# Full-array matmuls for the Z stages of a chunked delta-rule scan, and one transfer for values and keys

## What was changed

The two heads of a pair go through the Z stages in one matmul over the full array, with a block-diagonal 128x128 operand, instead of two matmuls of 64x64. For that the two halves of each chunk's 64 tokens change places within every head (keys, values and beta, not the queries), so that the cross block lies in the first half's rows and the cross term and the end of Z need 96 of the 128 rows. The order in a step of the loop is new on all three engines: Z is opened for the next group before this one's end, products go beside m alone (a second one of a step behind it), and q moves to y and the state. Values and keys lie side by side in one input; for quads 0 to 3 they are still loaded in two transfers, from quad 4 on in one.

```diff
...
-        cross = late.take(8 * PAIRS * H2).rearrange("p (g q i) -> p g q i", g=8, q=PAIRS)
+        cross = late.take(8 * PAIRS * WIDE).rearrange("p (g q i) -> p g q i", g=8, q=PAIRS)
-        inv_diag = common.take(8 * PAIRS * H2).rearrange("p (g q i) -> p g q i", g=8, q=PAIRS)
+        inv_diag = common.take(8 * PAIRS * P).rearrange("p (g q i) -> p g q i", g=8, q=PAIRS)
...
@@ -209,6 +214,10 @@
         def rows_of(head, count=H2):
 
             return slice(H2 * head, H2 * head + count)
+
+        def first_half(head):
+
+            return slice(H2 * head + BL, H2 * head + H2)
 
         def keys_of(h):
 
...
@@ -266,14 +275,13 @@
                     sp.wait_ge(ys_done, 4 * h + 4 - RING)
                 if h in (6, 7):
                     sp.wait_ge(np_done, 4 * h - 12)
-                sp.dma_start(ring(h)[:, :, :, D:D2].rearrange("r g p d -> r (g p) d"),
-                             k_in[:, QP * h:QP * h + QP, :]).then_inc(k_loaded[h % (RING // 4)], 16)
+                first = 0 if h >= TOGETHER else D
+                sp.dma_start(ring(h)[:, :, :, first:D2].rearrange("r g p d -> r (g p) d"),
+                             vk_in[:, QP * h:QP * h + QP, first:D2]).then_inc(k_loaded[h % (RING // 4)], 16)
 
             def load_v(h):
-                if h >= RING // 4:
-                    sp.wait_ge(ys_done, 4 * h + 4 - RING)
                 sp.dma_start(ring(h)[:, :, :, 0:D].rearrange("r g p d -> r (g p) d"),
-                             v_in[:, QP * h:QP * h + QP, :]).then_inc(v_loaded[h % (RING // 4)], 16)
+                             vk_in[:, QP * h:QP * h + QP, 0:D]).then_inc(v_loaded[h], 16)
 
             def load_kq(h):
                 sp.wait_ge(np_done, 4 * h - (12 if h in (4, 5) else 4))
...
@@ -404,9 +412,8 @@
                         load_inverse(h)
                 if n == 4 * 8 - 26:
                     load_k(8)
-                for h in range(3, QUADS):
-                    if n == 4 * h - 10:
-                        load_v(h)
+                if n == 2:
+                    load_v(3)
                 if n == min(W_LOADS):
                     ff.load_ab(sp)
                 for i in W_LOADS.get(n, ()):
...
@@ -534,44 +543,28 @@
                 if n >= 2:
                     pe.wait_ge(z_ready, n - 1)
                 for p in range(PAIRS):
-                    for e in range(2):
-                        own = rows_of(e)
-                        mm = pe.matmul(ps_z[n % 2][own, p, :], inv_diag[own, n % 8, p, :], group(n)[own, p, 0:D2],
-                                       start=(p == 0), stop=False, skip_group_check=True)
+                    mm = pe.matmul(ps_z[n % 2][:, p, :], inv_diag[:, n % 8, p, :], group(n)[:, p, 0:D2],
+                                   start=(p == 0), stop=False, skip_group_check=True)
                 mm.then_inc(z_open, 1)
 
-            def cross_z(n, g):
+            def cross_z(n):
 
                 pe.wait_ge(z_first_ready, n + 1)
                 if n > 0:
                     pe.wait_ge(cross_ready, n)
-                if g is not None:
-                    products_ready(g)
                 for p in range(PAIRS):
-                    for e in range(2):
-                        own = rows_of(e)
-                        mm = pe.matmul(ps_c[own, p, :], cross[own, n % 8, p, :], z_first[own, p, :], start=True, stop=True)
-                    if p == PAIRS - 1:
-                        mm.then_inc(cross_done, 1)
-                    if g is not None:
-                        products(g, p)
-
-            def end_z(n, g):
+                    mm = pe.matmul(ps_c[0:WIDE, p, :], cross[:, n % 8, p, :], z_first[:, p, :], start=True, stop=True)
+                mm.then_inc(cross_done, 1)
+
+            def end_z(n):
 
                 pe.wait_ge(cross_ready, n + 1)
-                if g is not None:
-                    products_ready(g)
                 for p in range(PAIRS):
-                    for e in range(2):
-                        own = rows_of(e)
-                        mm = pe.matmul(ps_z[n % 2][own, p, :], inv_diag[own, n % 8, p, :], z_cross[own, p, :],
-                                       start=False, stop=(p == PAIRS - 1), skip_group_check=True)
-                    if p == PAIRS - 1:
-                        mm.then_inc(z_done, 1)
-                    if g is not None:
-                        products(g, p)
-
-            def m_and_q(n):
+                    mm = pe.matmul(ps_z[n % 2][0:WIDE, p, :], inv_diag[0:WIDE, n % 8, p, 0:WIDE], z_cross[0:WIDE, p, :],
+                                   start=False, stop=(p == PAIRS - 1), skip_group_check=True)
+                mm.then_inc(z_done, 1)
+
+            def m_and_products(n, new):
 
                 pe.wait_ge(z_ready, n + 1)
                 if n < UPFRONT:
@@ -580,8 +573,8 @@
                     pe.wait_ge(p_ready, n - UPFRONT + 1)
                 if n > 0:
                     pe.wait_ge(m_ready, n)
-                if n > 0:
-                    pe.wait_ge(y_ready, n)
+                for g in new[0:1]:
+                    products_ready(g)
                 for p in range(PAIRS):
                     for e in range(2):
                         own = rows_of(e)
@@ -589,11 +582,12 @@
                                        start=True, stop=True)
                     if p == PAIRS - 1:
                         mm.then_inc(m_done, 1)
-                    for e in range(2):
-                        own = rows_of(e)
-                        pe.matmul(ps_y[rows_of(1 - e), p, :], z_all[own, n % 2, p, 0:H2],
-                                  group(n)[own, p, D2:D2 + C], start=(p == 0), stop=(n % CHUNKS == 0),
-                                  skip_group_check=True)
+                    for g in new[0:1]:
+                        products(g, p)
+                for g in new[1:]:
+                    products_ready(g)
+                    for p in range(PAIRS):
+                        products(g, p)
 
             def y_and_state(n):
 
@@ -601,23 +595,30 @@
                 pe.wait_ge(m_ready, n + 1)
                 if states_before(n) > 0:
                     pe.wait_ge(s_ready, states_before(n))
+                if n > 0:
+                    pe.wait_ge(y_ready, n)
                 for p in range(PAIRS):
                     if has_next(n):
                         for e in range(2):
                             own = rows_of(e)
-                            mm = pe.matmul(ps_s[own, p, :], group(n)[own, p, D:D + H2], z_all[own, n % 2, p, 0:D],
-                                           start=(p == 0), stop=not has_old, skip_group_check=True)
+                            pe.matmul(ps_s[own, p, :], group(n)[own, p, D:D + H2], z_all[own, n % 2, p, 0:D],
+                                      start=(p == 0), stop=not has_old, skip_group_check=True)
+                    for e in range(2):
+                        own = rows_of(e)
+                        mm = pe.matmul(ps_y[rows_of(1 - e), p, :], z_all[own, n % 2, p, 0:H2],
+                                       group(n)[own, p, D2:D2 + C], start=(p == 0), stop=not has_old,
+                                       skip_group_check=True)
+                    if has_old and has_next(n):
+                        for e in range(2):
+                            feats = rows_of(e, D)
+                            pe.matmul(ps_s[rows_of(e), p, :], mq[feats, n % 2, p, 0:H2],
+                                      state[feats, (n + 1) % 2, p, 0:D], start=False, stop=True,
+                                      skip_group_check=True)
                     if has_old:
                         for e in range(2):
                             feats = rows_of(e, D)
                             mm = pe.matmul(ps_y[rows_of(1 - e), p, :], state[feats, (n + 1) % 2, p, :],
                                            mq[feats, n % 2, p, D:D + C], start=False, stop=True, skip_group_check=True)
-                    if has_old and has_next(n):
-                        for e in range(2):
-                            feats = rows_of(e, D)
-                            mm = pe.matmul(ps_s[rows_of(e), p, :], mq[feats, n % 2, p, 0:H2],
-                                           state[feats, (n + 1) % 2, p, 0:D], start=False, stop=True,
-                                           skip_group_check=True)
                 mm.then_inc(ys_done, 1)
 
             def stay_warm():
@@ -643,29 +644,29 @@
             warm(1, 3 * C)
             pe.wait_ge(const_ready, CONSTS)
             pe.wait_ge(p_copied, UPFRONT)
+            start_z(0)
+            stay_warm()
             for n in range(LAST_MM):
+                if 1 <= n <= GROUPS:
+                    end_z(n - 1)
                 if n < GROUPS:
-                    start_z(n)
+                    cross_z(n)
+                if n < GROUPS - 1:
+                    start_z(n + 1)
                 if n == 0:
                     stay_warm()
+                if n == GROUPS + 1:
+                    ff.up(pe, 2)
```

(103 more changed lines are left out.)

13 lines of the change are left out of this document (5 added, 8 removed).

## The program it belongs to

```python
k_n = k / (np.linalg.norm(k, axis=-1, keepdims=True) + 1e-06)
for t in range(S):
    kt, vt, bt = (k_n[:, :, t], v[:, :, t], beta[:, :, t, None])
    y[:, :, t] = np.einsum('bhd,bhde->bhe', q[:, :, t], state)
    v_old = np.einsum('bhde,bhd->bhe', state, kt)
    state = state + bt[:, :, :, None] * np.einsum('bhd,bhe->bhde', kt, vt - v_old)
x = y.transpose(0, 2, 1, 3).reshape(B * S, H * D)
h = x @ w_in                     # layer 1: g = P(h) / Q(h), a ratio of polynomials
x = g @ w_out
h = x @ w_in2                    # layer 2: g = relu(h) ** 2
x = g @ w_out2
```

## Where the time went without the edit

| | |
|---|---|
| time, median of 3 runs | 1102.09 us (1099.27 to 1104.61) |
| time of the profiled execution | 1104.39 us |
| its span in the profile | 1102.7 us |
| TensorE matmul busy | 1029.9 us (93%) |
| TensorE weight load busy | 869.4 us (79%) |
| VectorE busy | 664.5 us (60%) |
| ScalarE busy | 594.0 us (54%) |
| GpSimd busy | 465.3 us (42%) |
| DMA packets | 177,816, of them 139,456 under 512 B; 77.27 MB |
| mean granted TensorE clock | 0.977 of full speed |

### Its profile

How to read it: one execution, slowest core, us unless ns; L and a number is a source line. 1 busy time by engine, 2 the same in 40 slices (tenths; PEclk the granted TensorE clock), 3 DMA queues, 4 the chain that set the end, 5 groups by cost and what they waited for, 6 DMA issues and landing times.

```text
span 1102.7 us, 25705 instructions
## 1 busy us (share of the span) xinstructions
PE 1029.9 (93%) x10186; PEld 869.4 (79%) x10186; DVE 664.5 (60%) x1124; ACT 594.0 (54%) x1160; POOL 465.3 (42%) x737
## 2 busy tenths in 40 slices
PE   9677677788889999999999999999999999999998
PEld 7376676688878888888888888888888888888887
DVE  5985586234459988797878879854343433333332
ACT  3653444334569787777877788653333323333322
POOL 4284804783059887778777878300000000000000
PEclk9898889899999999999999999999999999999999
DMA  9978787567522010100101011140101001010000
GB/s 215 203 159 172 161 184 157 116 139 196 127 66 72 15 58 1 58 1 1 59 1 58 1 58 59 42 129 1 58 1 32 26 1 58 1 58 1 3 28 29
DMA packets 177816, 77.27 MB, mean 70 GB/s; under 512 B 139456, under 2 KB 165184, under 8 KB 176576
## 3 DMA queue, kind: packets, MB, share of 16 engines
q1 hardware_dynamic: 167712, 70.90, 25.9%
q10 hardware_dynamic: 9984, 4.72, 1.7%
HBM read 54.63 MB, written 20.71 MB: 68 GB/s over the span
## 4 chain that ended last, share of the span: by engine, by line
PE 82%; issue 4%; POOL 4%; DVE 3%; DMA 3%; SPq 2%; ACT 1%; ACTq 0%; POOLq 0%; DVEq 0%
PE ps L1178 11%; PE ps L1180 11%; PE ps L1179 11%; PE ps L1164 11%; PE ps L1166 11%; PE ps L1165 11%; PE ps L588 3%; PE ps L553 2%; PE ps L539 2%; PE ps L567 2%; POOL shared L452 2%; POOL scan_x L445 1%; PE ps L608 1%; PE ps L493 1%; PE ps L618 1%
## 5 line engine op out<-in xcount | busy, mean ns | idle before, releaser
L1164 PE MATMUL ps<-x_split,weights 128*128 128x512 f32 x576 | 224.9, 390 | 2.7 <-DVE g_lo L1325 2.2
L1178 PE MATMUL ps<-g_hi,weights 128*128 128x512 f32 x576 | 224.2, 389 | 0.1
L1165 PE MATMUL ps<-x_split,weights 128*128 128x512 f32 x576 | 224.1, 389 | 0.0
L1166 PE MATMUL ps<-x_split,weights 128*128 128x512 f32 x576 | 224.1, 389 | 0.0
L1180 PE MATMUL ps<-g_hi,weights 128*128 128x512 f32 x576 | 224.1, 389 | 0.0
L1179 PE MATMUL ps<-g_lo,weights 128*128 128x512 f32 x576 | 224.1, 389 | 0.0
L1335 DVE TENSOR_TENSOR common<-common 128x512 f32<-128x512 f32 x96 | 66.3, 691 | 135.4 <-ACT common L1237 133.8
L1243 ACT ACTIVATE g_hi<-common 128x512 fp32r<-128x512 f32 x96 | 60.7, 633 | 142.1 <-PE ps L1180 137.6
L1164 PEld LDWEIGHTS ps<-x_split,weights 128*128 128x128 f32 x576 | 108.1, 188 | 26.4 <-DVE g_lo L1325 3.3
L1406 POOL TENSOR_TENSOR common<-common,g_hi 128x512 f32<-128x512 f32 x96 | 124.5, 1297 | 9.0 <-DVE g_hi L1313 9.0
L1399 POOL TENSOR_TENSOR common<-common 128x512 f32<-128x512 f32 x96 | 124.3, 1295 | 8.2 <-POOL common L1392 0.2
(11 more groups left out here) (117 smaller groups left out, 1917.3 us busy)
## 6 DMA issues: line engine op xcount, KB each, us to landing
scan_late<-kq_in SPq DMA_DIRECT2D x10, 896.0 KB, 7.3
shared<-w_in SPq DMA_DIRECT2D x32, 192.0 KB, 2.6
shared<-w_out SPq DMA_DIRECT2D x32, 192.0 KB, 3.2
scan_late<-q_in SPq DMA_DIRECT2D x12, 448.0 KB, 4.8
x_first<-y_t ACTq DMA_DIRECT2D x48, 96.0 KB, 3.5
shared<-x_first SPq DMA_DIRECT2D x6, 768.0 KB, 5.9
x_second<-shared SPq DMA_DIRECT2D x6, 768.0 KB, 4.2
shared<-x_second SPq DMA_DIRECT2D x6, 768.0 KB, 5.9
```

What stands on the lines that cost most here:

```text
L1164: pe.matmul(bank(n), lo, x_hi[:, slot, k, :], start=(k == 0), stop=False)
L1165: pe.matmul(bank(n), hi, x_lo[:, slot, k, :], start=False, stop=False)
L1166: mm = pe.matmul(bank(n), hi, x_hi[:, slot, k, :], start=False, stop=(k == KT - 1))
L1178: pe.matmul(ps_y[m], lo, g_hi[:, d, :], start=(f == 0), stop=False)
```

## On the chip

Change in run time: +4.7%.

The changed kernel took 1152.95 us (median of 4, 1146.94 to 1157.63), the kernel before 1100.74 us (median of 4): 1.0466 times as long, 95% interval 1.0407 to 1.0524. That is 52 us more, where 1095 us had been forecast, and above the range. The span of the profiled execution is 1152.7 us, against 1102.7 us before. Where some runs of a kernel were more than 1.5% above its fastest run, the times and ratios here are of the others.

A forecast was written before the change was run, and what follows sets the result against it. TensorE and its instruction supply were taken to bound most scan steps. 1102 - 9 (late steps) - 3 (joined transfers) + 3 (second product) + 2 (VectorE wait not absorbed) gave 1095 us, range 1083 to 1112.

The forecast's parts named there:

- The feed-forward is untouched, so only the scan can move.: Feed-forward from about 330 us: keeps TensorE busy without a gap, left alone by the change; time moves only in the scan before.
- The instruction supply gives about 27 records per us: Late scan steps: 104 instead of 128 matmul records shorten a step from 4.7 to about 4.3 us, 9 us in 24.
- The gaps shrink with the records and take up the longer work.: Scan steps of 4.7 us, phases about 3.8 us: the rest, gaps for nothing shown, is set by the record rate.
- TensorE's own work rises from 3.8 to 4.2 us a step: Scan step on TensorE: opening Z 0.86 instead of 0.66 us, other Z phases near 0.68 us, moved query matmuls perhaps 0.3 us.
- Scaling Z comes behind six inversion operations: Ten steps with VectorE's inversion: opening the next Z waits 1 to 1.5 us each, 12 us, 10 of them absorbed.
- A second product in steps 2 to 8 no longer hides beside Z: Scan steps 2 to 8: a second product loses its cover beside Z, which costs 3 us.
- Joined transfers give 3 us.: Crowded stage of the transfers: joining them spares 16,384 packets, worth about 3 us.
- The strongest way to the other side: Scan: gaps fixed, 0.4 us more TensorE work per step stays, VectorE wait adds 12 us; about 1112 us; chance of slower 0.29.

## Review

### Why the prediction was wrong

The main cause of the 52 us is VectorE's order together with the earlier opening of Z. In the changed kernel TensorE ends Z of one group, does one cross term of about 0.7 us, and then opens Z of the group after next in the same PSUM bank, so it has to wait for VectorE to scale the ended one. On VectorE that scaling stands behind whatever was put after the effective query of the step before: six inversion operations in steps 12 to 21, the take of a mid group in steps 3 to 9, sums, value scaling, weight splits. TensorE waited 57.3 us in 35 places for it, up to 5.1 us each. With the scaling moved ahead of that work, the weight splits left where they were, the kernel took 1119 us instead of 1153; 34 of the 52 us are this order (31 by the ratios to the kernel before); with two 64x64 matmuls per pair on both sides the same mending gave 24 us (1135 to 1111.5 us). The second cause is the full-array matmuls: two 64x64 matmuls per pair in their place gave back 7 us with VectorE's order mended (1119 to 1111.5 us), and 18 us without (1153 to 1135 us). Putting the opening of Z back to its old place was not tried.

- *The feed-forward is untouched, so only the scan can move.* Right: in the profiled executions the last scaling of Z started 50.6 us later, and the whole span was 50.0 us longer.
- *The instruction supply gives about 27 records per us, so a step with 24 records fewer gets shorter, 4.3 instead of 4.7 us; 9 us gained in 24 steps.* This step failed: the late steps took 11.0 us more. With VectorE's order mended and the full array kept, they took 116.3 us, or 5.06 us a step, with 104 records each; with two 64x64 matmuls per pair and 128 records each 108.4 us, or 4.71 us. Fewer records did not make a step shorter. That two stretches of the kernel before had 1320 and 1354 records in 50 us was read as a rate that something holds, but within such a step its trace has records much closer together, 76 in 2 us:

```profile
226.00:228.00 2.00, 2.00 (x76) 1.90 (x70) 0.22 (x1) 1.18 (x4) 1.69 (x5) 1.00 1.22 259
```

- *The gaps shrink with the records and take up the longer work.* They did neither. TensorE idled 0.68 us a late step before and 0.61 us in the changed kernel, now nearly all of it in front of the opening of Z, and its busy time rose from 4.02 to 4.56 us; the step grew by 0.48 us. What the gaps of the kernel before were stays open.
- *TensorE's own work rises from 3.8 to 4.2 us a step: 0.2 us for the opening of Z (0.66 to 0.86 us), nothing for the other two phases, 0.3 us for the query matmuls beside the state's.* The total is near, 0.54 us more instead of 0.4, its parts are not. With VectorE's order mended in both, a late step had 4.56 us of matmul time with the full array and 3.95 us with two 64x64 matmuls per pair, so the full array cost 0.6 us a step. Opening Z took 1.06 us from start to start, 0.133 us a record with 128 stationary columns; ending it took 0.755 us, 0.094 us a record with 96. The query matmuls cost nothing that shows: 3.95 us with their new place, 4.02 us before. The Trainium skill, in "TensorE: Matmul & The Clock Gate", section "LDWEIGHTS (loading the stationary operand)", says that a weight load takes time by its columns, whatever the rows, by its formula (an estimate for these shapes) 107 ns for 128 of them and 80 ns for 96. The trace agrees roughly in the ratio, 0.133 to 0.094 us, and has both records longer than that, by 24% and 18%. The moving operand had 96 columns in both phases. Whether the change of tile from phase to phase has a share in the difference was not told apart.
- *Scaling Z comes behind six inversion operations, 1 to 1.5 us in ten steps, and 10 of these 12 us pass in gaps that are there anyway.* The mechanism was seen, the size was not, and this term holds most of the miss: put at 2 us, it measured 31. These ten steps took 90.3 instead of 59.3 us, and 57.1 us with the order mended. The loop that was closed by it had to be summed around: effective query, inversion, scaling, opening Z, state, m, effective query again. In step 20 it took 10.7 us from the start of one effective query to the next: 0.5 us for the query itself, 4.5 us for inversion and a sum, 0.6 us for the scaling, 2.0 us for opening Z, 1.7 us for y and state, 1.3 us for m. In the kernel before the same step took 4.8 us. Almost nothing of it was hidden.
- Two things made that loop dearer than its parts before. The same matmuls of these ten steps took 62.3 us of busy time, against 49.6 us with the order mended, at a granted clock of 0.77 against 0.94 (0.87 in the kernel before); so 13 of the 33 us between these two kernels are slower matmuls and 20 are standing. In step 20 the clock was at its 1.2 GHz level from 211.8 to 218.4 us, with TensorE standing since 210.1 us, and the matmuls that opened Z behind that wait took 2.02 us. And the inversion, being late, now ran beside GpSimd's own: an operation of 128x150 took up to 0.62 us instead of 0.32. The two lines of VectorE's inversion came to 24.4 instead of 20.9 us, so this is the smaller part.
- *A second product in steps 2 to 8 no longer hides beside Z: 3 us.* Too small for the stage. Steps 0 to 12 took 15 us more. With VectorE's order mended it was still 8 us, with even halves too 7 us. The take of a mid group ahead of the scaling, which the forecast didn't count, is one of the things that the mended order moved for its 7 us.
- *Joined transfers give 3 us.* They gave nothing: in the kernel before, this part alone took 1099.57 us, 0.999 times as long (0.9964 to 1.0015). 16,512 packets fewer took the DMA engines nearly the same time.
- *The strongest way to the other side: the gaps are fixed, 0.4 us more TensorE work a step stays, and the wait has its full 12 us; 1112 us.* It named both things that happened. The first it priced well, at 0.4 us in each of 24 steps, 10 us, where the late steps took 11 us more; the wait it priced at less than half. And its sum is wrong: 1102 - 3 + 3 + 12 + 10 is 1124 us, so by its own terms the range should have reached 12 us further up. It would still have fallen 29 us short.

What stays open is the last 11 us (7 to 14 by the interval). With VectorE's order mended and even halves, only the order on TensorE and ScalarE and the transfers were left of the change, and the kernel took 1111.5 instead of 1100.4 us. The two profiled executions lie only 4 us apart (1108.1 and 1104.4 us), so their traces can't show all of it: steps 0 to 12 took 7 us more there, steps 12 to 24 took 4 us less. Of the 7 us, 4 are a longer wait for inverses from DRAM (6.5 against 2.6 us) and 2.4 are more matmul time. TensorE still waited 33.9 us in 28 places for the scaling of Z, a wait that the kernel before doesn't show, while its late steps were as long as before. Whether the place of the products or the early opening of Z is the reason wasn't tried.

### What to carry to other kernels

When a stage is moved forward in one engine's order, ask which buffer it needs and which engine frees that buffer, and then sum the whole loop through both engines' orders, side work included: here a scaling of 0.55 us cost 34 us because up to 4.5 us of other work stood ahead of it and only about 0.7 us of TensorE's work covered it. Put the operation that frees a buffer first, and work that waits for a slower engine or a transfer behind everything the loop needs; the first mending of the order lost 7 us again by putting weight splits ahead of the effective query. A number of records per us, however steady over long stretches, is no proof of a limit on instructions: look for a short stretch with more of them, and run a kernel with fewer. And add up the terms of the opposite case too before the range is set.

### What the runs showed of the hardware

- Tiles of 64x32 or 32x32 in turn with 64x64 were far slower than pairs of 64x64: at full granted clock a phase of 16 records with 96 moving columns took 2.3 us instead of 0.66 us, 3.5 times as long, and at the 1.2 GHz level 3.8 us; the whole kernel took 1284 us instead of 1135 us. At full clock a record started every 0.14 us and lasted 0.26 us, so on average fewer than two were under way at once; in even pairs one started every 0.041 us and lasted 0.24 us. The Trainium skill, in "TensorEngine Tiling (Array Packing)", section "Key Properties", says that changing the tiling mode drains TensorE, while different tiles can otherwise load weights and multiply in parallel. The trace is in line with both: even pairs did 16 records in 0.66 us, less than the 0.755 us of 8 records with 96 rows and columns, and the uneven ones changed their tile size at every matmul. That the drain is the cause was not tried by itself.
- In the kernel with uneven tiles the granted clock averaged 0.64 between 300 and 400 us, though TensorE showed matmuls for all 100 us.
- A float32 matmul with 128 rows, 128 stationary and 96 moving columns took 0.133 us a record in a row, one with 96 rows and 96 stationary columns 0.094 us.
- In step 20 five of VectorE's six inversion operations took 0.62 to 0.69 us while GpSimd worked on its own inversion (the first took 0.31 us), and 0.27 to 0.32 us for the same sizes in the kernel before, while GpSimd did not.
- Joining two rows of 192 bytes to one of 384 came with 16,512 packets fewer of 167,712; the packets' share of the DMA engines' time went from 25.9% to 25.5%.
